# High and low tokens as one matmul in seven groups, and a reordered opening

**Profiler page.** How to read it: one execution, slowest core, us unless ns; L and a number is a source line. 1 busy time by engine, 2 the same in 40 slices (tenths; PEclk the granted TensorE clock), 3 DMA queues, 4 the chain that set the end, 5 groups by cost and what they waited for, 6 DMA issues and landing times. The chain is left out here.

```text
span 1012.3 us, 18602 instructions
## 1 busy us (share of the span) xinstructions
PE 992.4 (98%) x7173; PEld 903.5 (89%) x7173; DVE 436.7 (43%) x1188; ACT 368.2 (36%) x906; POOL 340.5 (34%) x317
## 2 busy tenths in 40 slices
PE   8999999999999999999999999999999999999994
PEld 7999898989989898999999898899998989898983
DVE  4664343442535345353355534443534434444410
ACT  5553343334324342432344423433434233343410
POOL 2780022121211212110112424563828373745211
PEclk9999999999999999999999999999999999999998
DMA  6655244242423324230234242772626465564312
GB/s 231 198 184 124 84 153 109 73 131 85 137 96 125 104 77 133 84 115 26 102 105 136 44 135 45 179 171 71 160 73 151 95 156 109 137 134 109 58 18 36
DMA packets 83098, 113.79 MB, mean 112 GB/s; under 512 B 19264, under 2 KB 45888, under 8 KB 83008
## 3 DMA queue, kind: packets, MB, share of 16 engines
q1 hardware_dynamic: 69104, 84.74, 27.8%
q0 software_dynamic: 13472, 27.31, 13.3%
q10 hardware_dynamic: 432, 0.52, 0.2%
HBM read 83.52 MB, written 29.02 MB: 111 GB/s over the span
## 5 line engine op out<-in xcount | busy, mean ns | idle before, releaser
L885 PEld LDWEIGHTS bank<-xr,wr 128*128 128x128 f32 x2592 | 325.0, 191 | 9.6 <-issue 0.8
L885 PE MATMUL bank<-xr,wr 128*128 128x256 f32 x2592 | 327.7, 283 | 0.4 <-issue 0.4
L986 PE MATMUL bank<-wr 128*128 128x256 f32 (+1 forms) x1536 | 229.3, 309 | 0.7 <-DVE xr L1554 0.4
L986 PEld LDWEIGHTS bank<-wr 128*128 128x128 f32 x1536 | 226.7, 190 | 2.2 <-DVE xr L1554 0.8
L707 POOL DMA_INDIRECT arena<-x_rows,shared x120 | 132.1, 1101 | 145.1 <-DVE v_nat L1542 96.8
L902 PE MATMUL bank<-wr,hr 128*128 128x512 f32 x648 | 174.9, 405 | 0.0
L1170 ACT ACTIVATE arena<-bank 128x256 f32<-128x256 f32 x108 | 41.4, 384 | 265.9 <-PE bank L885 257.0
L902 PEld LDWEIGHTS bank<-wr,hr 128*128 128x128 f32 x648 | 113.8, 188 | 26.9 <-issue 5.8
L1430 DVE SCALAR_TENSOR_TENSOR arena<-arena,bank 128x256 f32<-128x256 f32 x108 | 45.4, 420 | 211.6 <-ACT arena L1170 189.8
L1001 PE MATMUL bank<-wr 128*128 128x512 f32 x576 | 132.8, 390 | 0.0
L1001 PEld LDWEIGHTS bank<-wr 128*128 128x128 f32 x576 | 107.5, 188 | 21.9
(11 more groups left out here) (140 smaller groups left out, 739.9 us busy)
## 6 DMA issues: line engine op xcount, KB each, us to landing
arena<-moe_w SPq DMA_DIRECT2D x40, 512.0 KB
arena<-moe_w SPq DMA_DIRECT2D x96, 128.0 KB
p_rows<-arena SPq DMA_DIRECT2D x28, 256.0 KB, 2.1
v_nat<-p_rows SPq DMA_DIRECT2D x112, 64.0 KB
arena<-gv SPq DMA_DIRECT2D x12, 512.0 KB, 4.0
out<-zeros POOLq DMA_DIRECT2D x20, 256.0 KB, 3.2
x_rows<-arena SPq DMA_DIRECT2D x9, 512.0 KB, 4.3
arena<-v SPq DMA_DIRECT2D x34, 128.0 KB, 3.2
```

Of the source, the lines that this page charges most:

```text
L885: mm = pe.matmul(o, gv_w[:, f, w, kk], xr[:, g % 2, x, kk], start=(m + kk + n == 0), stop=(kk == KC - 1 and n == 2), skip_group_check=True)
L986: mm = pe.matmul(ps_h[u % 2][:, 0:n], w1_r[e % 2][:, a, kk, f * P:(f + 1) * P], xT[p][:, b, kk], start=(kk + x == 0), stop=(kk == KC - 1 a ...
```

**Timings so far.**

| what | before |
| --- | --- |
| time, median of 3 | 1014.07 us (1013.69 to 1014.99) |
| profiled execution: its own time | 1014.13 us |
| profiled execution: span | 1012.3 us |
| TensorE busy over the span | 992.4 us (98%) |
| VectorE, ScalarE, GpSimd busy | 43%, 36%, 34% |
| 0 to 10 us: TensorE busy | 6.08 us |
| 110 to 480 us: TensorE, VectorE, ScalarE, GpSimd busy | 370.0, 162.2, 126.8, 65.3 us |
| 560 to 1012 us: TensorE busy | 437.1 us |
| one rounding of h on ScalarE (L1177) | 407 ns |
| one subtraction for h low on VectorE (L1436) | 607 ns |
| one 128x512 multiply on GpSimd (L638) | 992 ns |

**Reference program.**

```python
x = attention(q, k, v)          # (4, 8, 576, 64), window of 64, softmax; becomes 2304 tokens x 512
gate = 1 / (1 + exp(-(x @ w_gate)))            # 512 -> 1536
x = (gate * (x @ w_val)) @ w_out               # 1536 -> 512
noisy = x @ r_gate + log1p(exp(x @ r_noise)) * noise          # 8 experts
# the two best experts of each token, softmax of their two scores as weights
out[mask] += weight * (relu(x[mask] @ w1[e]) @ w2[e])         # 512 -> 1024 -> 512
```

**Modification.** In slots 12 to 95 the high and low tokens (neighbours in SBUF) pass as one moving operand of 512 columns, so that a bank holds two halves, which VectorE adds by a reduction into `gate` in SBUF; gate and value have a bank each in all slots, and neither takes turns any more. The low part of h is made by GpSimd in those slots. In the opening the second tile's keys and queries are sent ahead of values and weights, both by SyncE, zero products are fewer and stand elsewhere, and GpSimd's splits of output weights wait for the first four scalings. Routing places of a group are written one a slot.

```diff
+        def wide(c):
+            return FC <= c < LAST - FC
+        def row_of(c):
+            return 0 if wide(c) else c % 2
...
# sync: loads of the opening
+            load_k(1)
+            load_q(1)
             load_mixed(0)
             load_v(0)
-            load_k(1)
             load_first()
...
# gpsimd
+            def h_low(c):
+                r = c % 2
+                pool.wait_ge(h_hi, c + 1)
+                pool.tensor_tensor(hr[:, r, 1], gate[:, 0], hr[:, r, 0].bitcast(F32), ALU.subtract).then_inc(h_lo, 1)
...
+            pool.wait_ge(scaled_first, OPEN)
             split_out(0)
             split_out(1)
             for s in range(LAST):
+                if wide(s):
+                    h_low(s)
...
-                if s == 2 * FC:
+                if s == FC - 2:
...
-                if (g := at_slot(s, FC, 2 * FC + 2, EARLY)) is not None:
-                    place_rows(g)
+                for i in range(2 * CH):
+                    if (g := at_slot(s, FC, 2 * FC + 2 + i, EARLY - 1)) is not None:
+                        place_rows(g, [i])
+                if s == 2 * FC + 2 + FC * (EARLY - 1):
+                    place_rows(EARLY - 1)
...
# tensor: gate_val
-                if c >= 2:
-                    pe.wait_ge(h_done, c - 1)
-                else:
-                    pe.wait_ge(masked, OPEN - 1)
                 for m in range(2):
-                    o = ps_g[f % 2][:, m * GT:(m + 1) * GT]
+                    if c == 0:
+                        pe.wait_ge(masked, OPEN - 1)
+                    elif wide(c - 1):
+                        pe.wait_ge(vals_added if m else gates_added, c - FC)
+                    else:
+                        pe.wait_ge(h_done if m else gate_done, c)
                     for kk in range(KC):
-                        for n, (w, x) in enumerate(((m, 0), (m, 1), (2 + m, 0))):
-                            mm = pe.matmul(o, gv_w[:, f, w, kk], xr[:, g % 2, x, kk], start=(m + kk + n == 0),
-                                           stop=(kk == KC - 1 and n == 2), skip_group_check=True)
-                mm.then_inc(gv_done, 1)
+                        if wide(c):
+                            pe.matmul(ps_g[m].rearrange("p (a n) -> p a n", a=2), gv_w[:, f, m, kk], xr[:, g % 2, :, kk],
+                                      start=(kk == 0), stop=False, skip_group_check=True)
+                        else:
+                            for x in range(2):
+                                pe.matmul(ps_g[m][:, 0:GT], gv_w[:, f, m, kk], xr[:, g % 2, x, kk], start=(kk + x == 0),
+                                          stop=False, skip_group_check=True)
+                        mm = pe.matmul(ps_g[m][:, 0:GT], gv_w[:, f, 2 + m, kk], xr[:, g % 2, 0, kk], start=False,
+                                       stop=(kk == KC - 1), skip_group_check=True)
+                    mm.then_inc(gv_done if m else gates_up, 1)
...
             scores(1)
+            idle(3)
             scores(2)
-            idle(5)
             turn_p(0)
             scores(3)
             values(0)
-            idle(3)
+            idle(1)
             turn_p(1)
             idle(4)
             values(1)
-            idle(3)
             turn_p(2)
...
# scalar
             act.dma_start(qT[:, 0, 1], q[0, :, 1]).then_inc(q_in[0], 16)
-            act.dma_start(qT[:, 1], q[1]).then_inc(q_in[1], 16)
...
             def gates(c):
-                r = c % 2
-                act.wait_ge(gv_done, c + 1)
-                if c >= 2:
-                    act.wait_ge(h_lo, c - 1)
-                act.activation(gate[:, r], ps_g[r][:, 0:GT], ACT.Tanh, scale=0.5).then_inc(gate_done, 1)
+                r = row_of(c)
+                if wide(c):
+                    act.wait_ge(gates_added, c - FC + 1)
+                else:
+                    act.wait_ge(gates_up, c + 1)
+                    if c >= 2:
+                        act.wait_ge(h_lo, c if wide(c - 1) else c - 1)
+                act.activation(gate[:, r], gate[:, r] if wide(c) else ps_g[0][:, 0:GT], ACT.Tanh, scale=0.5).then_inc(gate_done, 1)
...
# vector
+            def add_gates(c):
+                dve.wait_ge(gates_up, c + 1)
+                dve.wait_ge(h_lo, c)
+                dve.tensor_reduce(gate[:, 0], ps_g[0].rearrange("p (a n) -> p n a", a=2), AX.X, ALU.add).then_inc(gates_added, 1)
+
+            def add_vals(c):
+                dve.wait_ge(gv_done, c + 1)
+                dve.wait_ge(h_done, c)
+                dve.tensor_reduce(gate[:, 1], ps_g[1].rearrange("p (a n) -> p n a", a=2), AX.X, ALU.add).then_inc(vals_added, 1)
...
                 g, f = divmod(s, FC)
+                if wide(s):
+                    add_gates(s)
+                    add_vals(s)
                 if 0 <= s < LAST:
                     h_rows(s)
                 if (n := stage(s, -17, SUM_LATE)) is not None:
                     sums(n)
-                if 0 <= s < LAST:
+                if not wide(s):
                     h_low(s)
```

More of the change, by code:

```diff
@@ L277, in attention_two_moe_program @@
         wo_lo = sem("wo_lo")
+        gates_up = sem("gates_up")
+        gates_added = sem("gates_added")
+        vals_added = sem("vals_added")
         gv_done = sem("gv_done")
@@ L675, in constants, with place_rows @@
                                    pattern=[[1, P]], channel_multiplier=-1).then_inc(consts2, 1)
-            def place_rows(g):
+            def h_low(c):
+                r = c % 2
+                pool.wait_ge(h_hi, c + 1)
+                pool.tensor_tensor(hr[:, r, 1], gate[:, 0], hr[:, r, 0].bitcast(F32), ALU.subtract).then_inc(h_lo, 1)
+            def place_rows(g, some=range(2 * CH)):
                 pool.wait_ge(tab_filled, 16)
@@ L682, in place_rows @@
                 pool.nop(nofuse=True)
[L683 to L686, removed]
+                for i in some:
+                    t, c = 2 * g + i // CH, i % CH
+                    pool.indirect_dma_start(places[:, :], bass.IndirectOffsetOnAxis(slot_i[:, t, c:c + 1], 0),
+                                            pairs[:, t, c], None).then_inc(placed if g < EARLY else placed_late, 16)
             def gather(n):
@@ L981, in up @@
                 else:
-                    pe.wait_ge(h_done, LAST - 1 + u)
+                    pe.wait_ge(h_done if u else gate_done, LAST)
                 n = HT if p == 0 else LT
@@ L1176, in h_high @@
                     act.wait_ge(hr_used, c - 1)
-                act.copy(hr[:, r, 0], gate[:, r]).then_inc(h_hi, 1)
+                act.copy(hr[:, r, 0], gate[:, row_of(c)]).then_inc(h_hi, 1)
             def y_copy(g):
@@ L1424, in split_low @@
                                   gv_f[:, f, 0].bitcast(F32), ALU.subtract).then_inc(gv_lo, 1)
-            def h_rows(c):
-                r = c % 2
+            def add_gates(c):
[6 more added lines that the diff above has]
+                dve.tensor_reduce(gate[:, 1], ps_g[1].rearrange("p (a n) -> p n a", a=2), AX.X, ALU.add).then_inc(vals_added, 1)
+            def h_rows(c):
+                r = row_of(c)
+                if wide(c):
+                    dve.wait_ge(vals_added, c - FC + 1)
+                else:
+                    dve.wait_ge(gv_done, c + 1)
                 dve.wait_ge(gate_done, c + 1)
-                dve.scalar_tensor_tensor(out=gate[:, r], in0=gate[:, r], scalar=1.0, in1=ps_g[r][:, GT:2 * GT],
+                dve.scalar_tensor_tensor(out=gate[:, r], in0=gate[:, r], scalar=1.0, in1=gate[:, 1] if wide(c) else ps_g[1][:, 0:GT],
                                          op0=ALU.add, op1=ALU.mult).then_inc(h_done, 1)
@@ L1435, in h_low @@
                 dve.wait_ge(h_hi, c + 1)
-                dve.tensor_tensor(hr[:, r, 1], gate[:, r], hr[:, r, 0].bitcast(F32), ALU.subtract).then_inc(h_lo, 1)
+                dve.tensor_tensor(hr[:, r, 1], gate[:, row_of(c)], hr[:, r, 0].bitcast(F32), ALU.subtract).then_inc(h_lo, 1)
             def y_copy(g):
```

**Predicted.** The prediction took TensorE, busy throughout 110 to 480 us, as the limit of the gated stage. From 1014.1 us, less 15.0 and 2.5, plus 1.5, it reached 998.1 us and predicted 998, range 993 to 1005 us.

**Effect.** The kernel needs nearly the same time, 0.26% less.

| what | before | with the change |
| --- | --- | --- |
| time, median of 9 | 1014.05 us (1013.69 to 1014.99) | 1011.37 us (1010.30 to 1012.34) |
| ratio to before, 95% interval | | 0.9974 (0.9963 to 0.9984) |
| profiled execution: its own time, span | 1014.13, 1012.3 us | 1012.34, 1010.6 us |
| first gate product starts at | 22.01 us | 23.01 us |
| slots 12 to 95 (wide), from start to start | 409.45 us | 406.97 us |

Faster by 2.7 us (0.3%) where 16 were forecast. Wide slots are the slots 12 to 95, in which the products are merged. The four lower rows are read from the starts of TensorE's products at the bounds of a stage. The execution profiled of the change is one of its slower ones (1012.34 us against the median of 1011.37), and in it the wide slots gave 2.5 us, the opening lost 1.0, and nothing else moved by more than 0.3.

A forecast was written before the change was run, and what follows sets the result against it.

The forecast's parts named there:

- 672 merged pairs: Gated stage, 84 slots: eight pairs of 256-column products each become eight of 512, saving 0.022 us a pair, 15.0 us.
- reordered opening: Opening: keys and queries sent first, transposes ahead of zero products, GpSimd no longer beside VectorE; 2.5 us saved.
- TensorE's waits for the new reductions: Gated stage: two PSUM reductions per slot on VectorE may stall crowded slots and the first group; 1.5 us allowed.
- The chain of h: Gated slots, after the last product: some 2.5 us, against 4.3 us until TensorE wants h.
- the crowded slots: Gated slots with masking, routing and two table loads on VectorE: may stall, within the 1.5 us allowed.
- The way to the other side: Single banks and GpSimd chain miss their slots, 0.3 us in each of 84, about 1022 us; slower given 0.07.

**Why the prediction was wrong.**

It forecast 998 us, from 993 to 1005; 1011.37 was measured, faster by 2.7 us and not 16.

| step | forecast | measured |
| --- | --- | --- |
| 672 merged pairs (eight in each of 84 slots) | -15.0 us | -5.0 us (672 x 7.4 ns) |
| reordered opening | -2.5 us | 0 (alone: ratio 1.0000, 0.9991 to 1.0010) |
| TensorE's waits for the new reductions | +1.5 us | +2.6 us (gone with the routing choice moved) |
| sum | -16.0 us | -2.4 us, against -2.7 measured |

**The main cause: the price of a product was read from busy time, and so the term for the merged pairs was three times too large.** The forecast divided a group's busy time by its count, 327.7 / 2592 = 126.4 ns for 256 columns and 230.6 for 512, and took the 22 ns between two of the one and one of the other as the gain. But busy time ends with the last product's tail. The trace of before already had the right number: 24 products in 3.03 us, of which the last record is 283 ns long, leave (3.03 - 0.283) / 23 = 119.4 ns from start to start. In streams of one width the starts stand 120 ns (256 columns) and 227 ns (512) apart, so a merged pair could save 239.4 - 227 = 12.4 ns at best. The tail, 0.16 us a slot (283 ns less 120), does not shrink with the number of products: the next work of TensorE starts 0.21 us after the last of 24 products and 0.21 us after the last of 16. Counting it took 10 of the 22 ns. Of the other 12.4, the 512-column product beside 256-column ones gave back 5: a pair took 351.7 ns, not 347. With the merging alone undone and all else of the change left, the kernel took 1015.51 us, 4.1 more than the change, and its products stood 119.9 ns apart, so the reductions did not slow them. With the waits taken out (the routing choice moved behind the gate reduction), slots 12 to 95 were 409.45 - 404.37 = 5.1 us shorter than before, about 672 x 7.4 ns again.

The Trainium skill says, on the page Perfetto Trace Analysis, that for judging how close a kernel is to its limit matmul busy time is a bad metric, because matmuls are pipelined (its opening note); the traces agree, 126.4 ns by busy time against 119.7 from start to start. The Trainium skill's page TensorE: Matmul & The Clock Gate, section Back-to-back issue gap, gives N / 2.4 + 2.5 ns as the isolated gap of one product of N columns at the full clock, so a fixed part of 2.5 ns; here the starts of 120 and 227 ns leave about 13 ns of fixed part, and the measurement decides. By the Trainium skill's figure the merging is worth an estimated 672 x 2.5 ns = 1.7 us; by the traces it is 5.0.

**The opening: a transfer took the place of a transfer.** The forecast counted 2.5 us for the wait for the second tile's keys (2.38 us) and the zero products ahead of the transposes (2.35 us), and did not ask what arrives next. The transposes did start 2.7 us earlier (8.24 instead of 10.94 us). But the value rows of the second tile are queued behind 1.5 MB of weights for the first two slots and 0.5 MB of keys and queries, and TensorE then waited 3.54 us for them. Their products start 0.80 us earlier than before (17.52 against 18.32), and behind the wait TensorE worked at a granted clock of 0.50 (1.2 GHz) until about 23 us, so the work from there to the first gate product took 5.49 us instead of 3.69. Before, the granted clock was 0.50 from 9 to 12 us, and full in that later stretch. Part of the price of the zero products was that clock: ten records of them took 2.35 us there, eight took 1.06 us at 11 us in the change, at the full clock. The new opening in the kernel before, without the merging, changed nothing (1014.26 us beside 1014.09). With 1 MB of those weights sent behind the value rows, the wait was 1.03 us, the clock stayed full, the first gate product came at 18.73 us instead of 23.01 (22.01 before), and the kernel took 1008.00 us.

**The waits: right in kind, too small.** VectorE went to 63% from 44% in the stretch from 110 to 480 us, as forecast (60%), and a reduction takes 0.69 us (0.7 estimated). The chain of h (reduction, tanh, multiplication, rounding, low part on GpSimd) never stopped TensorE within a group; most slots there are 0.04 to 0.09 us shorter than before. The single gate bank did at six group ends, 0.3 to 0.5 us each, where the eight short routing instructions that choose a token's first expert stood ahead of the gate reduction; the forecast had named routing among the crowded slots. With them between the two reductions the waits vanished and slots 12 to 95 took 2.60 us less. The first group, without its double bank, took 58.10 us instead of 57.95 in the trace of the change and 57.95 with the opening of before put back: it lost nothing that shows.

**The way to the other side**, that the single banks and the low part on GpSimd make TensorE lose 0.3 us in each of 84 slots, did not come: all waits for reductions together cost 2.6 us, not 25.

What stays open: why a 512-column product over two separate halves beside 256-column ones takes 235 ns rather than 227. Issuing equal widths together gave back 2.1 of the 5 ns a pair; the form of the moving operand was not tried by itself. Open too is which part of the new opening (order of loads, zero products, later splits on GpSimd) does what, as the three were only run together.

**What to carry to other kernels.**

Price a product by the distance between starts in a stream of its own width, never by busy time over count, and multiply only the difference between two such distances. When a reordered opening takes away one wait, add up the bytes ahead of the next operand in the queue: if it comes later than TensorE does, the gain is gone, and a fallen clock can take more. When a double buffer becomes a single one, look at the most crowded slot of the engine that frees it, not at its mean load.

**What the runs showed of the hardware.**

- Products with rounded float32 operands stand 120, 174 and 227 ns apart for 256, 384 and 512 columns at the full clock: about 13 ns and 0.418 ns a column ((227 - 120) / 256).
- After a standstill of 3.54 us (13.97 to 17.52) TensorE's granted clock was 0.50 until about 23 us; the same 16 value products took 1.12 us instead of 0.69. After one of 2.38 us (before, to 8.20) it was 0.50 from 9 to 12 us; after one of 2.68 us (to 16.65, in the change with its products of equal width issued together) it was 1.00 up to 17.8 us and then 0.50 from 18 to 21 us. After one of 1.03 us it stayed at 1.00.
- One 128x16 operation on VectorE with two SBUF operands (L1534) ran nine times in the change: 0.90 to 0.96 us in the six runs beside GpSimd's 128x512 multiplication, 0.17 in the other three. At 195.46 us that is 0.8 of the 2.3 us by which the gate reduction stood back (GpSimd's low part, the last thing it waits for, ended at 195.39, and it started at 197.70).
- Two reductions a slot, each reading 512 columns of PSUM, did not slow TensorE's stream: its 256-column products stood 119.9 ns apart with them and 119.7 without.
